# Counting four token tiles per matmul in the later passes of an expert's threshold search

## The diff under test

In the passes n = 2 to 5 of the six searches inside the expert stages, `count` makes eight matmuls in place of 24. The weights are, as before, a window of 128 columns of `pref_cols`, which is 16 tiles of 8 experts; the moving side now has the tests of four tiles (or, for the last eight tiles, of two) beside each other. The wanted sums are in four diagonal blocks of the result, at partitions 0, 32, 64 and 96, and `count_full` first copies three of them to partitions 0 to 7 and adds the four. The tests come in parts of 16 and 8 tiles in place of 12 and 12. `tail_sum` moves ahead of `late(3)`, and `x2_part(p, 0)` behind it. The spreads of passes 4 and 5 move from between gate and value to the middle of value's eight matmuls.

```diff
--- before.py
+++ after.py
@@ -606,7 +606,9 @@
     LEVELS = [slice(1, 64)] * 2 + [slice(1, 32)] * (NPASS - 3) + [slice(0, 32)]
     WARM = 22
 
-    SPREAD, CAND_SUM, CAND_BELOW = 64, 128, 192
+    SPREAD, CAND_SUM, CAND_BELOW, QUAD = 64, 128, 192, 256
+
+    FOURS = (slice(0, 16), slice(16, 24))
     ident, ones_bf, low_neg, iota_row, ids = (const[n] for n in ("ident", "ones_bf", "low_neg", "iota_row", "ids"))
     ident_bf, digits, e_rank, zeros, bounds = (const[n] for n in ("ident_bf", "digits", "e_rank", "zeros", "bounds"))
 
@@ -641,6 +643,9 @@
     theta = kept("theta", [P, NB], I32)
     full = kept("full", [P, NB], BF16)
     n_full = kept("n_full", [P, 1], BF16)
+
+    quarters = kept("quarters", [P, 3, 32], F32)
+    total = kept("total", [P, 32], F32)
     digit = kept("digit", [P, 1], I32)
 
     weighed = kept("weighed", [P, 32, E], BF16)
@@ -690,6 +695,10 @@
     psOut = [ctx.enter_context(nc.psum_tensor(f"psOut{n}", [P, 512], F32)) for n in range(TT)]
     psR = ctx.enter_context(nc.psum_tensor("psR", [P, 512], F32))
 
+    def by_four(r, n):
+
+        return n >= 2 and not (isinstance(r, int) and r == 0)
+
     def x_bank(p, a):
 
         return psOut[a] if isinstance(p, int) and p == 0 else psR
@@ -708,6 +717,7 @@
     g_done, v_done, sig_ready, prod_ready = sem("g_done"), sem("v_done"), sem("sig_ready"), sem("prod_ready")
     tile_done = sem("tile_done")
     landed = sem("landed")
+    quad_chain = sem("quad_chain")
     act_set, tabled = sem("act_set"), sem("tabled")
     p_hi_ready, p_lo_ready, out_done, y_ready = sem("p_hi_ready"), sem("p_lo_ready"), sem("out_done"), sem("y_ready")
 
@@ -923,9 +933,10 @@
                 link(r, dve.tensor_scalar(levels, thr_tab[:, n, LEVELS[n]], digit_of(r)[:, 0:1], base[:, 0:1], ALU.bitwise_or,
                                           ALU.bitwise_xor))
             for half in halves:
-                ts = slice(half * NT // 2, (half + 1) * NT // 2)
-                dve.tensor_tensor(above[:, ts, LEVELS[n]], best[:, ts].unsqueeze(2).to_broadcast([P, NT // 2, w]),
-                                  levels.bitcast(F32).unsqueeze(1).to_broadcast([P, NT // 2, w]),
+                ts = FOURS[half] if by_four(r, n) else slice(half * NT // 2, (half + 1) * NT // 2)
+                nt = ts.stop - ts.start
+                dve.tensor_tensor(above[:, ts, LEVELS[n]], best[:, ts].unsqueeze(2).to_broadcast([P, nt, w]),
+                                  levels.bitcast(F32).unsqueeze(1).to_broadcast([P, nt, w]),
                                   ALU.is_ge).then_inc(above_ready, 1)
             if n > 0:
 
@@ -938,6 +949,21 @@
         def count_full(r, n):
 
             dve.wait_ge(count_done, r * NPASS + n + 1)
+            if by_four(r, n):
+                w = LEVELS[n].stop - LEVELS[n].start
+                for k in range(1, 4):
+                    moved = dve.tensor_copy(quarters[0:E, k - 1, 0:w], psR[32 * k:32 * k + E, QUAD + k * w:QUAD + (k + 1) * w])
+                moved.then_inc(quad_chain, 1)
+                dve.wait_ge(quad_chain, 4 * ((r - 1) * (NPASS - 2) + n - 2) + 1)
+                dve.tensor_tensor(total[0:E, 0:w], psR[0:E, QUAD:QUAD + w], quarters[0:E, 0, 0:w], ALU.add).then_inc(quad_chain, 1)
+                dve.tensor_tensor(quarters[0:E, 1, 0:w], quarters[0:E, 1, 0:w], quarters[0:E, 2, 0:w], ALU.add).then_inc(quad_chain, 1)
+                sums = 4 * ((r - 1) * (NPASS - 2) + n - 2)
+                dve.wait_ge(quad_chain, sums + 3)
+                dve.tensor_tensor(total[0:E, 0:w], total[0:E, 0:w], quarters[0:E, 1, 0:w], ALU.add).then_inc(quad_chain, 1)
+                dve.wait_ge(quad_chain, sums + 4)
+                dve.tensor_scalar(full[0:E, LEVELS[n]], total[0:E, 0:w], CAP - 0.5, None, ALU.is_ge, ALU.add,
+                                  accum_out=n_full[0:E, :]).then_inc(n_full_ready, 1)
+                return
             dve.tensor_scalar(full[:, LEVELS[n]], psR[:, LEVELS[n]], CAP - 0.5, None, ALU.is_ge, ALU.add,
                               accum_out=n_full[:, :]).then_inc(n_full_ready, 1)
 
@@ -1056,8 +1082,6 @@
             dve.tensor_tensor(ps[0][0:TAIL, 0:CAP], ps[0][0:TAIL, 0:CAP], prod[0:TAIL, 0, :], ALU.add).then_inc(tail_summed, 1)
 
         def x2_part(p, q):
-            if q == 0:
-                tail_sum(p)
             dve.wait_ge(x2_hi_ready, 3 * p + q + 1)
             if q == 0:
 
@@ -1120,9 +1144,13 @@
                     split_lo(dve, p, n_expert - 1)
             for j in range(3):
                 early(n)
-                if j > 0:
-                    x2_part(p, j - 1)
+                if j == 1:
+                    tail_sum(p)
+                elif j == 2:
+                    x2_part(p, 1)
                 late(n)
+                if j == 1:
+                    x2_part(p, 0)
                 n += 1
             x2_part(p, 2)
             for f in range(M2):
@@ -1317,6 +1345,20 @@
     def tensor(pe):
         def count(r, n):
             pe.wait_ge(pref_ready, r + 3)
+            if by_four(r, n):
+                w = LEVELS[n].stop - LEVELS[n].start
+
+
+                for part, fours in enumerate(FOURS):
+                    pe.wait_ge(above_ready, 2 * (r * NPASS + n) + part + 1)
+                    k = (fours.stop - fours.start) // 4
+                    tests = above[:, fours, LEVELS[n]].rearrange("p (k j) w -> p j k w", j=4)
+                    for j in range(4):
+                        t = fours.start + j
+                        ins = pe.matmul(psR[:, QUAD:QUAD + k * w], pref_cols[:, t * E:t * E + P], tests[:, j],
+                                        start=(t == 0), stop=(t == 19))
+                ins.then_inc(count_done, 1)
+                return
             for t in range(NT):
                 if t % (NT // 2) == 0:
                     pe.wait_ge(above_ready, 2 * (r * NPASS + n) + t // (NT // 2) + 1)
@@ -1353,12 +1395,14 @@
                 ins = pe.transpose(x_bank(p, a)[:, t * P:(t + 1) * P], xg[:, t, a * P:(a + 1) * P], ident[:, :])
             ins.then_inc(xt_done, 1)
 
-        def blocks(out_ap, parts, cols, hi, lo, last_ready=None, order=(0, 1, 2)):
+        def blocks(out_ap, parts, cols, hi, lo, last_ready=None, order=(0, 1, 2), halfway=None):
 
             passes, waited = [], last_ready is None
             for a in order:
                 passes += [(4, hi, 2), (4, lo, 2)] if a == 2 else [(2 * a, hi, a), (2 * a, lo, a), (2 * a + 1, hi, a)]
             for k, (w, x, a) in enumerate(passes):
+                if k == len(passes) // 2 and halfway is not None:
+                    halfway()
                 if a == order[2] and not waited:
                     pe.wait_ge(*last_ready)
                     waited = True
@@ -1408,7 +1452,7 @@
             if k1 == M1:
                 ins.then_inc(f2_done, 1)
 
-        def gate_or_value(p, f, g):
+        def gate_or_value(p, f, g, halfway=None):
             s = f % 2
             if f == 0 and g == 0:
                 pe.wait_ge(x2_lo_ready, 3 * p + 2)
@@ -1416,7 +1460,7 @@
             if f >= 2:
                 pe.wait_ge((sig_ready, p_lo_ready)[g], M2 * p + f - 1)
             blocks(ps[2 * s + g][:, 0:CAP], lambda w, c: Wgv[:, g, w, c], slice(f * P, (f + 1) * P), x2_hi, x2_lo,
-                   (x2_lo_ready, 3 * p + 3) if f == 0 and g == 0 else None, (0, 2, 1)).then_inc((g_done, v_done)[g], 1)
+                   (x2_lo_ready, 3 * p + 3) if f == 0 and g == 0 else None, (0, 2, 1), halfway).then_inc((g_done, v_done)[g], 1)
 
         def rows_out(p, f):
             s = f % SLOTS
@@ -1482,8 +1526,11 @@
                 n += 1
             for f in range(M2):
                 gate_or_value(p, f, 0)
-                mid(n)
-                gate_or_value(p, f, 1)
+
+                late = more is True and f < 2
+                if not late:
+                    mid(n)
+                gate_or_value(p, f, 1, (lambda: mid(n)) if late else None)
                 if f >= 2:
                     rows_out(p, f - 2)
                 end(n)
```

## What the kernel has to compute

```python
def _moe_ref(x, w_gate, w1, w2):            # 3072 x 320, E = 8 experts, F = 1024
    cap = N // E                             # 384 tokens for each expert
    flat = (x @ w_gate).flatten()
    for idx in np.argsort(-flat):            # best logits first
        tok, e = int(idx) // E, int(idx) % E
        if assigned[tok] >= 0 or counts[e] >= cap:
            continue
        assigned[tok] = e
        counts[e] += 1
    for e in range(E):
        h = np.maximum(x[assigned == e] @ w1[e], 0.0)
        out[assigned == e] = h @ w2[e]

def _moe2_ref(x, w_gate, w_val, w_out):      # F2 = 1536
    gate = 1.0 / (1.0 + np.exp(-(x @ w_gate)))
    return gate * (x @ w_val) @ w_out
```

## The kernel as it stood

| what | value |
|---|---|
| median of 3 runs | 851.44 us (850.82 to 852.66) |
| the profiled execution | 850.71 us, span 849.0 us, granted TensorE clock 0.977 |
| TensorE matmuls busy | 803.9 us (95% of the span) |
| VectorE busy | 540.2 us (64%) |
| ScalarE busy | 294.1 us (35%) |
| chain that ended last, TensorE's share | 85% |
| of it `count`'s matmuls (L1324) | 4% |
| of it the tests (VectorE L927) | 1% |

### One profiled run, no edit

How to read it: one execution, slowest core, us unless ns; L and a number is a source line. 1 busy time by engine, 2 the same in 40 slices (tenths; PEclk the granted TensorE clock), 3 DMA queues, 4 the chain that set the end, 5 groups by cost and what they waited for, 6 DMA issues and landing times.

```text
span 849.0 us, 17703 instructions
## 1 busy us (share of the span) xinstructions
PE 803.9 (95%) x6511; PEld 764.7 (90%) x6511; DVE 540.2 (64%) x1410; ACT 294.1 (35%) x554; POOL 124.5 (15%) x154
## 2 busy tenths in 40 slices
PE   6999999944999999999999999999999999999995
PEld 3899999942889999998999899989999999999995
DVE  7888888868777556646764676467556653653221
ACT  5445555422324322431243134214321432342221
POOL 3333333333001010110011010101010110101001
PEclk9999999965999999999999999999999999999998
DMA  7778887344213101300130032013101300320000
GB/s 135 153 159 168 172 162 163 80 118 131 67 36 95 36 25 51 116 15 8 49 114 24 0 99 65 23 30 97 37 23 49 114 15 8 104 62 24 1 1 24
DMA packets 126884, 60.54 MB, mean 71 GB/s; under 512 B 106545, under 2 KB 120113, under 8 KB 126833
## 3 DMA queue, kind: packets, MB, share of 16 engines
q1 hardware_dynamic: 124144, 51.21, 25.1%
q0 software_dynamic: 2688, 8.65, 2.9%
HBM read 50.80 MB, written 9.04 MB: 70 GB/s over the span
## 4 chain that ended last, share of the span: by engine, by line
PE 85%; DVE 6%; issue 1%; ACT 1%; DMA 1%; POOL 1%; DVEq 0%; ACTq 0%; SPq 0%; POOLq 0%
PE ps L1365 42%; PE psOut L1429 14%; PE ps L1406 8%; PE psI L491 4%; PE psR L1324 4%; PE psS L480 2%; PE psT L462 2%; PE psJ L497 2%; PE psX L522 2%; PE psE L472 1%; DVE shared L927 1%; PE psX L516 1%; PE psU L507 1%; PE psR L1353 1%; PE psR L1342 0%
## 5 line engine op out<-in xcount | busy, mean ns | idle before, releaser
L1365 PE MATMUL ps<-x_hi,Wgv 128*128 128x384 f32 x960 | 280.8, 342 | 0.7 <-DVE x_lo L1070 0.7
L1365 PE MATMUL ps<-x_lo,Wgv 128*128 128x384 f32 x576 | 193.8, 337 | 0.0
L1365 PEld LDWEIGHTS ps<-x_hi,Wgv 128*128 128x128 f32 x960 | 176.7, 188 | 1.3 <-DVE x_lo L1070 1.3
L1429 PE MATMUL psOut<-Wo,h_hi 128*128 128x320 f32 x564 | 125.2, 309 | 0.0
L1220 ACT ACTIVATE h_hi<-ps 128x384 fp32r<-128x384 f32 x96 | 47.2, 491 | 184.1 <-DVE ps L1077 184.1
L1365 PEld LDWEIGHTS ps<-x_lo,Wgv 128*128 128x128 f32 x576 | 108.4, 188 | 0.0
L1429 PEld LDWEIGHTS psOut<-Wo,h_hi 128*128 128x128 f32 x564 | 96.9, 188 | 0.0
L1406 PE MATMUL ps<-h_hi,W 128*128 128x384 f32 x320 | 93.9, 346 | 0.0
L1077 DVE TENSOR_TENSOR ps<-results,ps 128x384 f32<-128x384 f32 x96 | 53.9, 561 | 53.1 <-PE ps L1365 49.9
L1429 PE MATMUL psOut<-Wo,h_lo 128*128 128x320 f32 x282 | 87.2, 309 | 0.0
L1365 PE MATMUL ps<-x_hi,W 128*128 128x384 f32 x315 | 86.7, 340 | 0.0
(11 more groups left out here) (218 smaller groups left out, 1290.0 us busy)
## 6 DMA issues: line engine op xcount, KB each, us to landing
raw<-in_moe_w_dram SPq DMA_DIRECT2D x15, 512.0 KB, 4.4
raw<-in_moe_w_dram SPq DMA_DIRECT2D x16, 480.0 KB, 3.7
raw<-in_moe_w_dram SPq DMA_DIRECT2D x16, 256.0 KB, 3.8
q_raw<-in_q_dram SPq DMA_DIRECT2D x24, 160.0 KB, 2.7
k_raw<-in_k_dram SPq DMA_DIRECT2D x24, 160.0 KB, 3.2
v_aug<-in_v_dram SPq DMA_DIRECT2D x24, 160.0 KB, 3.4
o_raw<-in_o_gate_dram SPq DMA_DIRECT2D x24, 160.0 KB, 3.4
x_dram<-x_sb SPq DMA_DIRECT2D x24, 160.0 KB, 1.9
```

The lines of the kernel that those rows point to most:

```text
L1365: ins = pe.matmul(out_ap, parts(w, cols), x[:, a, :], start=(k == 0), stop=(k == len(passes) - 1))
L1429: ins = pe.matmul(psOut[t][:, 0:DM], x[:, PS + s, cols], Wo[:, f, w, :], start=(f == 0 and n == 0), stop=(f == M2 - 1 and n == 2))
```

## On the chip

Change in run time: +0.37%.

| | before | after |
|---|---|---|
| median | 851.47 us (850.82 to 852.66, 6 runs) | 855.22 us (853.82 to 856.12, 6 runs) |
| ratio after/before | | 1.0037, 95% interval 1.0028 to 1.0047 |
| span of the profiled execution | 849.0 us | 851.8 us |
| granted TensorE clock | 0.977 | 0.976 |

What follows compares the result with a forecast made beforehand. The prediction took TensorE to bound the expert stages. Per search, 1.16 + 0.9 us saved against 2.2 us added became, with delays partly hiding each other, a 0.2 us gain, six times about 1.3 us: 850.1 us, range 846.0 to 853.5.

Steps and rivals of the forecast that it cites:

- The merge: VectorE, between each count and its spread: copies, additions and comparison estimated at 1.2 us instead of 0.28, 0.9 us more.
- The late spreads: Passes 4 and 5: pass 4's hides the comparison but leaves four value matmuls (0.7 us); pass 5's comes 0.7 us later.
- The shorter counts: TensorE, passes 2 to 5: eight matmuls take about 0.32 us instead of 0.61, 0.29 us less in 24 counts, 7 us.
- The tests of pass 3: Count of pass 3 loses about 1.0 us waiting for its tests; moving the low parts leaves 0.1, saving 5 us overall.
- The waits it makes: TensorE waits per search: 0.8 us at pass 3's spread, 0.9 at pass 5's count, 0.45 to the ranks, 0.1 at gate.
- The sum: Per search, 1.16 + 0.9 us saved against 2.2 added; delays partly hiding each other, a 0.2 us gain, six times 1.3.
- The counter-case: VectorE's added operations cost 1.6 us rather than 1.2 per pass, giving 854 us; slower by over 0.2% had chance 0.20.

## Looking back

### Why the prediction was wrong

**The main cause.** The merge of the four partial sums lies on the chain from count to spread to tests to count, and that chain has hardly any slack. Put alone into a kernel with 24-matmul counts and the low parts (three operations of `x2_part`) behind the tests of pass 3, the three copies and three additions made a search 1.75 us longer (80.51 us from one search to the next against 78.76 us) and the kernel 857.2 us in place of 845.94 us. Eight wide matmuls per count, with tests in parts of 16 and 8 tiles, then gave back 0.24 us per search. The part that helps most, the low parts behind the tests, is worth 0.94 us per search: alone it made the kernel 845.94 us, ratio 0.9935 (0.9915 to 0.9954). The full change is 855.22 us, ratio 1.0037 (1.0028 to 1.0047).

**The late spreads overlap with the merge.** Moving the spreads of passes 4 and 5 into the middle of value's matmuls costs 1.22 us per search when there is no merge (79.98 us against 78.76 us from one search to the next; 853.54 us, ratio 1.0011, 0.9998 to 1.0025): the spread of pass 4 comes 0.69 us later, and so do the tests and the count behind it. With the merge and the wide matmuls in place and the spreads at their old places the search is 1.51 us longer than with the low parts alone (80.27 us; 855.24 us, ratio 1.0028, 1.0018 to 1.0039), with the late spreads as well 1.40 us (80.16 us). So either of the two uses up what the low parts had won. Taking the merge with its wide matmuls out of the kernel after and leaving the late spreads gives back 0.18 us per search; taking out the late spreads alone gives back nothing.

**The shorter counts: near in size, small in worth.** The prediction gave 0.29 us per count, 7 us in all. The counts of passes 2 and 4 fell from 0.61 to 0.35 us. Those of passes 3 and 5 stretch, because the second part of their tests comes late. Against a kernel with the merge and 24 matmuls per count the four fell by 0.27, 0.21, 0.26 and 0.20 us, 0.94 us per search; 0.24 us of it arrived. Behind a count TensorE waits for the comparison, and VectorE doesn't begin the merge when the count is done. After the count of pass 3, which ended at 397.22 us, it made the postponed low parts until 398.44 us and began to copy at 398.48 us. After that of pass 4, ended at 402.42 us, it made a low part from 402.79 us, for which it had waited for ScalarE, and began to copy at 403.38 us. After that of pass 5, ended at 406.72 us, it made the product of gate and value from 406.80 us and copied from 407.39 us. With the merge alone the spreads of passes 3, 4 and 5 came 2.46, 2.08 and 1.87 us behind their counts; with the wide matmuls added 2.64, 2.34 and 2.06 us. Of the time saved at these counts 0.18, 0.26 and 0.19 us came back as waiting.

By the Trainium skill, "TensorE: Matmul & The Clock Gate", section "Wait — 56ns, not 53.3ns?", matmuls don't follow one another closer than about 25 ns however narrow they are. The trace agrees: 24 matmuls of 31 columns in 0.61 us are 25.4 ns each.

**The tests of pass 3: right.** The prediction put the wait there at about 1.0 us and said 0.1 would stay, 0.9 us saved. With only the low parts moved, TensorE needed 2.34 us from the spread of pass 2 to the end of the count of pass 3, in place of 3.26 us: 0.92 us less.

**The merge: estimated at 1.2 us, measured 1.32 us.** The single comparison before took 0.20 us with its accumulator read, not the 0.28 us assumed, since the read overlaps it. So the merge adds 1.12 us to each pass and not 0.9 us. The three copies took 0.58 us, 0.19 us each with no overlap, where two additions that wait for nothing start 0.10 us apart. By the Trainium skill, "VectorE: DVE Perf Modes", section "Two Vector instructions with no wait between them", an instruction whose first input from a memory starts in another group of 32 partitions than that of the last instruction that read this memory starts only when every earlier one has finished. The trace agrees: each copy reads from another such group, at partitions 32, 64 and 96, and they ran end to end. No run here changes the partitions alone.

**The waits it makes: near.** At the spread of pass 3 the prediction had 0.8 us; the spread came 0.97 us later behind its count. For the count of pass 5 it had 0.9 us, and 0.1 us at the gate. From the end of the count of pass 4 to the end of that of pass 5 TensorE needed 0.67 us more, or 0.84 us without what the shorter count itself saved (0.17 us). On the way to the ranks it had 0.45 us, and 0.51 us was measured.

**The sum: the step that gave the wrong sign.** The prediction's own terms per search were 1.16 us for the shorter counts and 0.9 us for the tests of pass 3 saved, and 0.8, 0.9, 0.45 and 0.1 us added, which is 2.25 us (it wrote 2.2): a loss of 0.19 us. It then said that the delays partly hide each other and turned this loss into a gain of 0.2 us, with no row behind it. What overlap there is, between late spreads and merge, was already in the terms; the delays that were left stand one behind the other in TensorE's timeline, 0.97, 0.84 and 0.51 us, and add up. The measured pieces sum to a loss of 0.50 us per search, six times 3.0 us, against 2.8 us between the spans and 3.75 us between the medians. Of the 0.7 us between the forecast and the measured search, 0.4 us is this step. The other 0.3 us is in the terms, most of it the shorter counts: booked at 1.16 us, they saved 0.91 us of TensorE's time against the kernel before, with the stretching of two of them.

**The counter-case.** The strongest way to a slower kernel was put at 854 us, if the merge took 1.6 us. It took 1.32 us and the kernel was slower still, so not the length of the merge but its price was underestimated. With the three copies made a second time, 0.58 us more in each of four passes, a search took 2.40 us longer (one run), about all of the 2.3 us that VectorE was given.

What stays open: the first count of the first search inside the expert stages began between 221.2 and 222.7 us in seven of the eight traces and at 228.4 us in that with the copies made twice, though all these kernels are the same up to there. That is why the steps here are told by the distance from one search to the next and not by medians alone.

### What to carry to other kernels

Where one engine is full and another feeds it through a short chain, count an operation by what it does to the chain, not to the full engine: here 0.94 us fewer on TensorE bought 0.24 us, and 1.1 us more on VectorE in each of four passes cost 1.75 us. If the terms of a sum add up to a loss, don't turn it into a gain by an overlap that no row shows. Order the feeding engine's program so that what is waited for comes first; moving three operations behind the tests was worth more than all else in the change. And try each part of a bundled change alone, and in pairs where they delay the same thing: the best kernel here is one part of it.

### What the runs showed of the hardware that wasn't expected

Three copies of 8 x 31 elements from three groups of partitions take 0.58 us, 0.19 us each, while two independent additions start 0.10 us apart (393.71 and 393.81 us).

With the merge added and the low parts left ahead of the tests of pass 3, TensorE sat idle for 1.84 to 1.94 us in each of six searches. In three of them the granted clock then fell to 0.50, 1.2 GHz, for some 3 us (0.50 from 404 to 407 us in one), and that search was 1.6 us longer; in the other three, after the same wait, it stayed at 1.00. In the kernel after, with waits up to 0.83 us, it stayed at 1.00 in all six, and so it did with the copies made twice, where waits reached 1.40 us. So a wait in such a kernel can cost nearly twice its length.
